# Weights of two expert layers as high and low halves, with the last layer's weights streamed in chunks

**Trace summary.** One profiled execution on the slowest core, in us unless ns is written; L12 is line 12 of the kernel. 1 busy time (PEld: TensorE's weight loads), 2 busy tenths in 40 slices (PEclk: granted clock), 3 DMA queues, 4 the chain that ended last, 5 costly groups with the idle time before them and its releaser, 6 DMA issues.

```text
span 1284.5 us, 46951 instructions
## 1 busy us (share of the span) xinstructions
PE 1204.7 (94%) x21600; PEld 1054.7 (82%) x21600; DVE 531.8 (41%) x965; ACT 424.5 (33%) x958; POOL 130.0 (10%) x145
## 2 busy tenths in 40 slices
PE   4768999999999999999999999999999999999998
PEld 3667888888888888888888888888888888888787
DVE  5655434433534434443443443353443444443110
ACT  2553333233233333332333323323333333333111
POOL 6560000010000000100010001000100010000000
PEclk9989999999999999999999999999999999999999
DMA  7344112111111110210111211111111021100000
GB/s 238 96 126 155 53 26 64 32 45 59 42 39 63 29 53 24 69 54 24 58 54 26 64 32 43 61 42 39 51 41 53 24 65 48 34 24 6 6 11 11
DMA packets 73875, 66.89 MB, mean 52 GB/s; under 512 B 47888, under 2 KB 56848, under 8 KB 73296
## 3 DMA queue, kind: packets, MB, share of 16 engines
q1 hardware_dynamic: 73680, 63.89, 16.7%
HBM read 56.00 MB, written 3.93 MB: 47 GB/s over the span
## 4 chain that ended last, share of the span: by engine, by line
PE 89%; DVE 7%; issue 2%; ACT 1%; DMA 0%; DVEq 0%; ACTq 0%
PE bank L539 25%; PE bank L416 19%; PE bank L585 16%; PE bank L559 8%; PE bank L568 7%; PE bank L433 3%; PE bank L440 3%; PE bank L456 2%; DVE t_b L739 2%; PE bank L446 2%; PE bank L513 1%; DVE suf L707 1%; PE bank L485 1%; DVE cum L713 1%; DVE ak L719 1%
## 5 line engine op out<-in xcount | busy, mean ns | idle before, releaser
L585 PE MATMUL bank<-w_out,gt 128*128 128x320 f32 x768 | 233.9, 432 | 0.0
L739 DVE TENSOR_TENSOR t_b<-bank,level 128x512 bf16<-128x512 f32 x120 | 82.3, 686 | 265.4 <-PE bank L416 265.4
L585 PEld LDWEIGHTS bank<-w_out,gt 128*128 128x128 f32 x768 | 133.1, 189 | 34.4
L606 ACT ACTIVATE x_b<-bank 128x512 bf16<-128x512 f32 x120 | 71.6, 597 | 203.8 <-PE bank L416 203.6
L802 DVE TENSOR_TENSOR h_t<-bank,h_t 128x256 f32<-128x256 f32 x144 | 61.2, 425 | 174.2 <-PE bank L539 174.2
L670 ACT ACTIVATE gt<-bank 128x256 f32<-128x256 f32 x192 | 73.6, 384 | 175.6 <-PE bank L539 173.3
L539 PE MATMUL bank<-x_hi,w_in_hi 128*128 128x256 f32 x576 | 128.7, 331 | 2.5 <-ACT gt L670 1.4
L416 PE MATMUL bank<-t_b,xt_b 64*64 64x64 bf16 x2688 | 75.3, 197 | 42.3 <-DVE t_b L739 39.8
L559 PE MATMUL bank<-x_t,w_exp 128*128 128x256 f32 x432 | 111.9, 395 | 0.9 <-ACT gt L606 0.9
L416 PEld LDWEIGHTS bank<-t_b,xt_b 64*64 64x64 bf16 x2688 | 56.5, 111 | 65.4 <-DVE t_b L739 44.6
L539 PEld LDWEIGHTS bank<-x_hi,w_in_hi 128*128 128x128 f32 x576 | 86.8, 189 | 21.1 <-ACT gt L670 3.5
(11 more groups left out here) (110 smaller groups left out, 1928.2 us busy)
## 6 DMA issues: line engine op xcount, KB each, us to landing
st<-bk SPq DMA_DIRECT2D x24, 512.0 KB, 4.1
dec<-wdec SPq DMA_DIRECT2D x24, 260.0 KB, 3.0
ak<-a_in SPq DMA_DIRECT2D x48, 128.0 KB, 3.8
r<-rv_in SPq DMA_DIRECT2D x24, 256.0 KB, 2.7
v<-rv_in SPq DMA_DIRECT2D x24, 256.0 KB, 2.6
tv<-vt_in SPq DMA_DIRECT2D x48, 80.0 KB, 2.7
vu<-vt_in SPq DMA_DIRECT2D x48, 80.0 KB, 2.7
out<-gt SPq DMA_DIRECT2D x24, 160.0 KB, 2.1
```

What stands on the lines that cost most here:

```text
L585: final = nc.tensor.matmul(bank[P_DOWN[t]][:, 0:DM], gt[:, at:at + PB], w_out2[:, m, :], start=(m == 0), stop=(m == M2 - 1))
L606: return nc.scalar.activation(o, i, ACT.Copy, scale=scale)
L739: nc.vector.tensor_tensor(t_b[:, :, :], pt(P_T), wide(level_mask[x]), ALU.mult).then_inc(e_t, 1)
```

**Timings so far.**

| quantity | value |
| --- | --- |
| time, median of 3 runs (lowest to highest) | 1287.46 us (1285.4 to 1290.1) |
| the profiled execution's own time | 1286.18 us |
| its span in the profile | 1284.5 us |
| TensorE busy | 1204.7 us, 94% |
| VectorE busy | 531.8 us, 41% |
| ScalarE busy | 424.5 us, 33% |
| GpSimd busy | 130.0 us, 10% |
| share of TensorE in the chain that ended last | 89% |
| mean granted TensorE clock | 0.996 |

**Reference program.**

```python
# r, k, v, w, a, b: (4, 8, 768, 40)
for t in range(S):
    y[:, :, t] = einsum('bhd,bhde->bhe', rt, state)
    Sa = einsum('bhde,bhe->bhd', state, at)
    state = state * wt[:, :, None, :] - einsum('bhd,bhe->bhde', Sa, bt) + einsum('bhd,bhe->bhde', vt, kt)
x = y.transpose(0, 2, 1, 3).reshape(3072, 320)
h = maximum(maximum(x @ w1, x @ w2), x @ w3)      # w1, w2, w3: 320 x 768
x = h @ w_out                                     # 768 x 320
h = x @ w_in                                      # 320 x 2048
x = (h * tanh(log1p(exp(h)))) @ w_out2            # 2048 x 320
```

**Modification.**

`w1` joins the weights kept as high and low halves, so that all `h` tiles are eight float32r products. The last weight is no longer held in SBUF: each unit loads its 16 row chunks (128 x 320) anew into four raw buffers, ScalarE copies each to a high half, GpSimd subtracts for the low half, and a `down` step is three float32r products for each of its two token tiles (high x high, high x low, low x high). Mish runs twice on each `up` tile, once to the high half and once in float32, and GpSimd makes the activation's low half. To make room, `x_t` has one buffer, `ys` shares `ut`, the output tile lies over `h_t`, and the raw weights are staged in seven loads. The scaling steps (`S0` to `S4`) and the scatter of the recurrence's output (`O0` to `O2`) are named in `SLOT` and stand in front of the portions of their slots.

```diff
-        w_exp = sb("w_exp", [PB, KT, F1])
-        split = ("w2", "w3", "w_in2")
+        split = ("w1", "w2", "w3", "w_in2")
-        w_out2 = sb("w_out2", [PB, M2, DM])
+        wh, wl = (sb(n, [PB, WS, DM], F32R) for n in ("wh", "wl"))      # WS = 2
...
+        ys = ut
-        x_t = [sb(f"x_t{q}", [PB, KT, NT]) for q in range(2)]
+        x_t = sb("x_t", [PB, KT, NT])
...
+        room = sb("room", [PB, M1 * NT + GR * NT + WR * DM])            # GR = 2, WR = 4
+        h_t = room[:, 0:M1 * NT].rearrange("p (m t) -> p m t", m=M1)
+        gr = room[:, M1 * NT:(M1 + GR) * NT].rearrange("p (m t) -> p m t", m=GR)
+        wr = room[:, (M1 + GR) * NT:].rearrange("p (m n) -> p m n", m=WR)
+        gh, gl = (sb(n, [PB, GT, NT], F32R) for n in ("gh", "gl"))
+        yo = room[:, M1 * NT - TT * DM:M1 * NT].rearrange("p (t n) -> p t n", t=TT)
...
-        SLOT = ("z P", "u", "P", "s", "sum ru", "P", "y", "decay P", "s0", "P", "ak", "P", "rv", "P", "bt kt P", "")
-        SCALE = {7: 0, 9: 1, 10: 2, 11: 3, 13: 4}
+        SLOT = ("z P", "u", "P", "s", "sum ru", "P", "y", "decay S0 P O0", "s0", "S1 S2 P O1", "ak", "S3 P O2", "rv", "S4 P", "bt kt P", "")
+        SCALE, SCATTER = ("S0", "S1", "S2", "S3", "S4"), ("O0", "O1", "O2")
...
+        CUT_AT = [(-1, i) for i in range(10, 16)] + [(g, i) for g in range(2) for i in range(1, 13)]
...
 # SyncE
+            def load_chunk(n):
+                if n >= WR:
+                    sp.wait_ge(wl_ok, n - WR + 1)
+                m = n % M2
+                sp.dma_start(wr[:, n % WR, :], wo2[m * PB:(m + 1) * PB, :]).then_inc(w_landed[n % WR], 16)
...
+                if kind == "up" and g * M2 + x[0] + WS < UNITS * M2:
+                    load_chunk(g * M2 + x[0] + WS)
...
 # GpSimd
+                if kind == "xs" and g == 0:
+                    for n in range(WS):
+                        low_chunk(n)
+                if kind == "up":
+                    n = g * M2 + x[0]
+                    pool.wait_ge(m_g, n + 1)
+                    pool.tensor_tensor(gl[:, n % M2 % GT, :], gr[:, n % GR, :], gh[:, n % M2 % GT, :], ALU.subtract).then_inc(gl_ok, 1)
+                if kind == "down" and g * M2 + x[0] + WS < UNITS * M2:
+                    low_chunk(g * M2 + x[0] + WS)
+
+            def low_chunk(n):
+                pool.wait_ge(wh_ok, n + 1)
+                pool.tensor_tensor(wl[:, n % WS, :], wr[:, n % WR, :], wh[:, n % WS, :], ALU.subtract).then_inc(wl_ok, 1)
...
 # TensorE
                 if kind == "h":
...
-                    if j == 0:
-                        for k in range(KT):
-                            final = nc.tensor.matmul(o, w_exp[:, k, m * PB:(m + 1) * PB], x_t[u % 2][:, k, :], start=(k == 0), stop=(k == KT - 1))
-                    else:
-                        final = in_halves(o, w_hi[("w2", "w3")[j - 1]], w_lo[("w2", "w3")[j - 1]], x_hi, x_lo, m)
+                    name = ("w1", "w2", "w3")[j]
+                    final = in_halves(o, w_hi[name], w_lo[name], x_hi, x_lo, m)
...
                 if kind == "down":
                     if m == 0:
-                        pe.wait_ge(wo_landed, 16)
                         pe.wait_ge(m_g, u * M2 + 2)
-                    pe.wait_ge(m_g, u * M2 + m + 1)
+                    pe.wait_ge(gl_ok, u * M2 + m + 1)
+                    pe.wait_ge(wl_ok, u * M2 + m + 1)
                     for t in range(TT):
-                        at = m % GT * NT + t * PB
-                        final = nc.tensor.matmul(bank[P_DOWN[t]][:, 0:DM], gt[:, at:at + PB], w_out2[:, m, :],
-                                                 start=(m == 0), stop=(m == M2 - 1))
+                        tok = slice(t * PB, (t + 1) * PB)
+                        for i, (g_, w_) in enumerate(((gh, wh), (gh, wl), (gl, wh))):
+                            final = nc.tensor.matmul(bank[P_DOWN[t]][:, 0:DM], g_[:, m % GT, tok], w_[:, m % WS, :],
+                                                     start=(m == 0 and i == 0), stop=(m == M2 - 1 and i == 2))
                     final.then_inc(p4, 1)
...
 # ScalarE
+            def high_chunk(n):
+                act.wait_ge(w_landed[n % WR], 16 * (n // WR + 1))
+                if n >= WS:
+                    act.wait_ge(p4, n - WS + 1)
+                copy(wh[:, n % WS, :], wr[:, n % WR, :]).then_inc(wh_ok, 1)
...
                 if kind == "up":
                     act.wait_ge(p3, u * M2 + m + 1)
                     act.wait_ge(p4, u * M2 + max(m + 1 - GT, 0))
-                    act.wait_ge(stored, u * 16 * TT)
-                    nc.scalar.activation(gt[:, m % GT * NT:(m % GT + 1) * NT], bank[up_bank(m)][:, 0:NT], ACT.Mish).then_inc(m_g, 1)
+                    act.wait_ge(gl_ok, max(u * M2 + m + 1 - GR, 0))
+                    for t in (gh[:, m % GT, :], gr[:, m % GR, :]):
+                        final = nc.scalar.activation(t, bank[up_bank(m)][:, 0:NT], ACT.Mish)
+                    final.then_inc(m_g, 1)
-                if kind == "down" and m == M2 - 1:
-                    act.wait_ge(p4, u * M2 + M2)
-                    for t in range(TT):
-                        copy(yo[:, t, :], bank[P_DOWN[t]][:, 0:DM]).then_inc(e4, 1)
+                if kind == "down":
+                    if m == M2 - 1:
+                        act.wait_ge(p4, u * M2 + M2)
+                        for t in range(TT):
+                            copy(yo[:, t, :], bank[P_DOWN[t]][:, 0:DM]).then_inc(e4, 1)
+                    if u * M2 + m + WS < UNITS * M2:
+                        high_chunk(u * M2 + m + WS)
```

More of the change, by code:

```diff
@@ L34 @@
 GT = 3
+GR = 2
+WR, WS = 4, 2
 HROWS = (0, C)
@@ L47, in sem @@
             return ctx.enter_context(nc.semaphore(name))
-        w_exp = sb("w_exp", [PB, KT, F1])
         w_mid = sb("w_mid", [PB, M1, KT * PB])
-        split = ("w2", "w3", "w_in2")
-        cols = {"w2": F1, "w3": F1, "w_in2": F2}
+        split = ("w1", "w2", "w3", "w_in2")
+        cols = {"w1": F1, "w2": F1, "w3": F1, "w_in2": F2}
         w_hi = {n: sb(f"{n}_hi", [PB, KT, cols[n]], F32R) for n in split}
         w_lo = {n: sb(f"{n}_lo", [PB, KT, cols[n]], F32R) for n in split}
-        w_out2 = sb("w_out2", [PB, M2, DM])
+        wh, wl = (sb(n, [PB, WS, DM], F32R) for n in ("wh", "wl"))
         ident = sb("ident", [PB, PB])
@@ L81, in recurrence_and_experts @@
         n_b, x_b, xt_b, t_b = (sb(n, [PB, NPP, C], BF16) for n in ("n_b", "x_b", "xt_b", "t_b"))
-        zt, ut, s0, ys = (sb(n, [PB, NPP, C]) for n in ("zt", "ut", "s0", "ys"))
-        x_t = [sb(f"x_t{q}", [PB, KT, NT]) for q in range(2)]
+        zt, ut, s0 = (sb(n, [PB, NPP, C]) for n in ("zt", "ut", "s0"))
+        ys = ut
+        x_t = sb("x_t", [PB, KT, NT])
         x2_hi = sb("x2_hi", [PB, KT, NT], F32R)
@@ L88, in recurrence_and_experts @@
         x_hi, x_lo = x2_hi, x2_lo
-        h_t = sb("h_t", [PB, M1, NT])
-        gt = sb("gt", [PB, GT * NT])
-        yo = gt[:, 0:TT * DM].rearrange("p (t n) -> p t n", t=TT)
+        room = sb("room", [PB, M1 * NT + GR * NT + WR * DM])
[4 more added lines that the diff above has]
+        yo = room[:, M1 * NT - TT * DM:M1 * NT].rearrange("p (t n) -> p t n", t=TT)
+        YO_TILE = (M1 * NT - TT * DM) // NT
         bank = [ctx.enter_context(nc.psum_tensor(f"bank{i}", [PB, 512], F32)) for i in range(8)]
@@ L112, in recurrence_and_experts @@
         s_const, s_zero = (ctx.enter_context(nc.semaphore(n)) for n in ("s_const", "s_zero"))
-        w1_landed, wm_landed, wo_landed = sem("w1_landed"), sem("wm_landed"), sem("wo_landed")
-        raw_landed = [sem(f"raw_landed{i}") for i in range(5)]
+        wm_landed = sem("wm_landed")
+        raw_landed = [sem(f"raw_landed{i}") for i in range(7)]
+        w_landed = [sem(f"w_landed{i}") for i in range(WR)]
+        wh_ok, wl_ok, gl_ok = sem("wh_ok"), sem("wl_ok"), sem("gl_ok")
         hi_cut, lo_cut = sem("hi_cut"), sem("lo_cut")
@@ L155, in recurrence_and_experts @@
         PORTIONS += parts(flow, 2 * len(FILLED) - len(PORTIONS))
[L157 to L173, removed]
+        wide_weights = {"w1": w1, "w2": w2, "w3": w3, "w_in2": wi2}
+        spare = w_mid[:, :, :].rearrange("p k n -> p (k n)")
+        F = slice(0, F1)
@@ new lines, in recurrence_and_experts @@
+        STAGED = [("w1", range(KT), F, spare[:, 0:KT * F1]), ("w2", range(KT), F, room[:, 0:KT * F1]),
+                  ("w_in2", (0,), slice(0, F2 // 2), room[:, KT * F1:KT * F1 + F2 // 2]), ("w3", range(KT), F, spare[:, 0:KT * F1]),
+                  ("w_in2", (1,), slice(0, F2), room[:, 0:F2]),
+                  ("w_in2", (0,), slice(F2 // 2, F2), room[:, KT * F1:KT * F1 + F2 // 2]), ("w_in2", (2,), slice(0, F2), spare[:, 0:F2])]
+        AFTER = {3: 0, 4: 1, 5: 2, 6: 3}
+        PIECES = [(i, k, slice(at, at + w)) for i, (n, ks, at_, _) in enumerate(STAGED) for k in ks
+                  for w in (384 if n != "w_in2" else 512,) for at in range(at_.start, at_.stop, w)]
@@ L175, in raw_dmas, with staged, cut_through @@
+        def staged(i, k, at):
+            ks, cs, t = STAGED[i][1:]
```

(105 more changed lines are left out.)

**After the run.** The edit saved 4.4% of the run time.

The changed kernel takes 1232.35 us (median; 1231.32 to 1232.8), the kernel before 1288.78 us in the same comparison: a ratio of 0.9563, 95% interval 0.954 to 0.9587, or 56.4 us less. The prediction was 1245 us.

A forecast was written before the change was run, and what follows sets the result against it. TensorE, busy 193.97 of 200 us in the steady stretch, was taken to bound the kernel. From 1287 us, 64 leave through cheaper products and 22 return through Mish waits and queueing: 1245 us, range 1218 to 1278.

The forecast's parts named there:

- The prices of the products: TensorE's cheaper products: 0.20 us less in 192 down steps, 38 us, and 0.36 us less in 72 h tiles, 26 us.
- What comes back through Mish: Mish, run twice, frees the bank after some 1.0 us; the next up waits 0.15 us in some 110 steps, 17 us.
- The allowance of 5 us for the rest: Longer first cuts and queueing behind the new chunk copies may add 5 us.
- The way to be slower: ScalarE and GpSimd set the pace, low halves stretching the up-down period to 2.4 us: about 1334 us; chance of slower 0.12.

**Why the prediction was right, and where its sum was wrong.**

**The main cause.** The kernel became 56.4 us faster (ratio 0.9563) through two gains of about the same size; a third is small at most. First, the scaling steps stand in front of the portions: with that reorder alone the kernel before took 1260.65 us, 25.3 us less, and with it undone the changed kernel took 1257.99 us, 25.6 us more. Second, `w1` as eight float32r products in place of three float32 ones: with float32 products put back for `w1`, the changed kernel took 1258.18 us, 25.8 us more. What remains, 56.4 - 25.3 - 25.8 = 5.3 us, is all that the last layer's change brought on balance; the kernel before itself came out between 1285.99 and 1288.78 us in these comparisons, and by the ratios in place of the medians 2 us remain, so the third gain is hardly more than the noise. Its products are cheaper: with the down steps alone as float32 again the changed kernel took 1253.38 us, 21.0 us more. But the work that makes their halves holds TensorE up for most of that.

**The step that failed: the reorder was priced at nothing.** The sum named the two kinds of product, Mish and some queueing; of the scaling steps in front of the portions it said nothing. Yet TensorE's waits for VectorE's masked product `t_b` stood in the profile of the kernel before, 27.4 us between 140 and 1100 us, in gaps of up to 1.48 us. A scan of 1.24 us stood on VectorE between the last maximum of a portion of three `h` tiles and the mask that TensorE needed next. Moved in front of the portion, the scan runs while TensorE is in it; the waits fell to 4.1 us, both in the changed kernel and in the kernel before with the reorder alone. A TensorE that is 97% busy in the steady stretch hid this: 3% of 960 us is 29 us.

**The prices of the products held.** Forecast: 0.20 us less for each of 192 down steps, 38 us, and 0.36 us less for each of 72 h tiles, 26 us. Measured: 25.8 us for `w1`. For the down steps, the changed kernel with float32 downs took 1253.38 us, and with float32r downs and one Mish pass 1217.98 us; the difference, 35.4 us, is the down product's gain when Mish doesn't hide it. A float32 product of 256 columns took 0.43 us, worked out from a period, against 0.117 for a float32r one, a ratio of 3.7. The Trainium skill (FP8 and Floating Point Precision, section TensorE Precision Notes) says that a true float32 product takes four passes through the array and that the reduced form reads the 4-byte values and truncates them. If float32r is that reduced form, which the page does not say by name, the ratio agrees.

**What comes back through Mish was sized nearly right, in part by luck.** Forecast: the bank is free some 1.0 us after a down step of 0.88 us began, so the next up waits about 0.15 us in some 110 steps, 17 us. Measured: without the second pass the changed kernel took 1217.98 us, 14.4 us less, and in the tail the up-down period fell from 1.96 us to the 1.82 of the products alone. But the two passes overlap and were over after 0.86 us, not 1.0. The up started late by only 0.03 us of the 0.14; the rest is the up's first weight load, which with one pass started 0.14 us ahead of its product, under the down step, and with two had to wait for Mish.

**The allowance of 5 us for the rest was too small.** It was meant for longer first cuts and for queueing behind the chunk copies. The largest part that it had not named is the end of each unit, where three downs follow one another: the last waits 0.8 us for GpSimd's low half of the last chunk. With that low half cut to 32 of 320 columns the kernel took 1223.75 us, 8.6 us less. The first three ups of a unit lost 0.45 us more, to Mish and, behind it, to GpSimd's first low half.

**The balance.** With the sizes measured one at a time: -25.3 (order), -25.8 (`w1`), -35.4 (down products), +14.4 (second Mish), +8.6 (last low half) is -63.5 us. The other 7.1 us are not isolated by a run; the opening ups (0.45 us x 12 = 5.4), a later start (the third output product of the recurrence at 123.34 us against 121.50) and a stretch of slower clock in the tail (1.5 us) are together of that size. The forecast of 1245 us (range 1218 to 1278) came out 12.7 us too high, because the 25.3 us that it missed is larger than the waits that it missed. So its nearness says little: with the scaling steps put back, which is the kernel that its sum priced, the changed kernel took 1257.99 us, 13.0 us above the forecast, and the gain that it had not seen carried it to 12.7 us below. That the two errors are of opposite sign is luck.

**The way to be slower did not come.** ScalarE and GpSimd were to stretch the period to 2.4 us. GpSimd's two low halves took 0.777 + 0.883 = 1.66 us for each step, more than the 1.37 us of the forecast, but still less than the period, which came to 1.96 us: in a stretch of ups and downs late in the run GpSimd was busy for 10.68 of 13 us, and TensorE for all 13.

**What to carry to other kernels.**

On an engine that takes its work in order, ask of every step that is off the critical path what it stands behind and what stands behind it: a scan of 1.24 us put after a step that waits for TensorE delayed the next thing that TensorE needed, and moving the scaling steps with it brought 25.3 us, as much as cheaper products for a whole weight (25.8 us). When a product gets cheaper, set its new length against the work that used to hide under it; here two Mish passes were over 0.86 us after a down step of 0.88 us began, too late for the next up to load its weights under that step, and two buffers no longer covered two down steps in a row. A busy share of 97% still holds some 30 us of waits in a millisecond, and the chain of waits, by line, says whose they are.

**What the runs showed of the hardware.**

VectorE's second scan got slower beside GpSimd: its mean rose from 1256 ns before to 1523 ns after, while the first scan stayed at 1242 and 1241. In the timeline after, one such scan took 1.69 us while GpSimd was scaling a tile of 512 columns; in the second step of the same unit the scan started first, and GpSimd's product was the longer one:

```profile
323.99 1.18 POOL L404 TENSOR_TENSOR st<-st,suf 128x512 f32<-128x512 f32 x1
...
324.58 1.69 DVE L767 TENSOR_TENSOR_SCAN cum<-dec,one 128x520 f32<-128x520 f32 x1
...
374.40 1.36 DVE L767 TENSOR_TENSOR_SCAN cum<-dec,one 128x520 f32<-128x520 f32 x1
...
374.62 2.13 POOL L402 TENSOR_TENSOR st<-st,suf 128x512 f32<-128x512 f32 x1
```

Where GpSimd started first, the scan took 1.69 us in place of 1.24, with 0.59 us in common; where the scan started 0.22 us earlier, as GpSimd was ending another subtraction, it took 1.36 us and GpSimd's product 2.13 us in place of 1.18. In the kernel before with the reorder alone the same scan took 1.24 us where GpSimd stood still and 1.34 us where they had 0.24 us in common.

The Trainium skill (GPSIMD Engine Reference, section Key points) says that GpSimd shares its SBUF interfaces with VectorE and contends with VectorE instructions that have two SBUF inputs. The scan has two, and the trace agrees, with 1.69 us here against 1.24. No run isolates what this costs the kernel; neither instruction is among TensorE's waits between 140 and 1100 us.

The granted clock fell for a few microseconds at the start of the last unit. Busy time by stretch of the kernel after, columns as in the earlier trace rows:

```profile
1150.00:1163.00 13.00, 13.00 (x94) 12.08 (x92) 0.00 (x0) 7.76 (x22) 10.68 (x15) 1.00 0.31 85
1163.00:1166.00 3.00, 1.27 (x9) 0.92 (x7) 2.21 (x3) 2.04 (x7) 1.74 (x2) 1.00 0.00 0
1166.00:1170.00 4.00, 4.00 (x21) 4.00 (x22) 0.42 (x1) 0.59 (x2) 0.89 (x1) 0.57 0.59 188
1170.00:1180.00 10.00, 10.00 (x87) 10.00 (x87) 2.97 (x7) 1.15 (x3) 0.00 (x0) 1.00 0.07 25
```

After 3 us in which TensorE was busy for 1.27, the clock was granted at 0.57 of 2.4 GHz, most of it at the lower level of 1.2 GHz, and then in full again. The 18 h tiles of that unit took 19.42 us, against 17.88 in the profile with one Mish pass, where nearly the same gap (idle stretches of 0.69 and 0.95 us against 0.78 and 0.95 here) brought no fall; that is 1.5 us. The clock also fell near the start: from 104 to 108 us it was granted at 0.50, the lower level, after 4 us in which TensorE did nothing, while the kernel before had 1.00 there and 2.11 us of work in the 4 us ahead of it. That falls into the later start of the kernel after.
